# Token ranks by a scan along the tiles, a pick table shared between two engines, and gates made later

### Which function is being tuned?

```python
def _moe_ref(x, expert_emb, tau, w1, w2):
    xn = x / (np.linalg.norm(x, axis=-1, keepdims=True) + 1e-06)
    en = expert_emb / (np.linalg.norm(expert_emb, axis=-1, keepdims=True) + 1e-06)
    logits = xn @ en.T / tau
    expert_idx = np.argmax(logits, axis=1)
    probs = np.exp(logits - logits.max(-1, keepdims=True))
    probs /= probs.sum(-1, keepdims=True) + 1e-09
    gate_w = probs[np.arange(N), expert_idx]
    for e in range(E):
        mask = expert_idx == e
        h = np.maximum(x[mask] @ w1[e], 0.0)
        out[mask] = gate_w[mask, None] * (h @ w2[e])

def reference(x, state, ...):
    attn_out = _attn_ref(x, state)              # B, H, S + Ns, D
    x = attn_out rearranged to 4608 rows of 512
    x = _moe_ref(x, ...)
    h = x @ w_in
    return (h * np.clip(h + 3.0, 0.0, 6.0) / 6.0) @ w_out
```

### Which lines change?

The ranks now come from a running sum along the tiles, made by VectorE's scan for each expert (restarted by a zero in `same_expert` at the first tile), and two products: minus the rows from the own row on within the tile (`upto_bf` is the triangle minus one), plus the running sum added over all partitions. Two products of 8 columns give the counts. The one-hot table is laid out by expert and then tile. The masks and their making at the start are gone. ScalarE scales the second half of the pick table, and the gate's last two steps follow behind the token list.

```diff
@@ -89,8 +89,8 @@
         embT = sb("embT", [P, KD, E])
         ones_bf = sb("ones_bf", [P, P], BF16)
         before_bf = sb("before_bf", [P, P], BF16)
-        chunk_rows = 3
-        counts_mask = sb("counts_mask", [P, chunk_rows, TILES + 2, E], BF16)
+        upto_bf = sb("upto_bf", [P, P], BF16)
+        same_expert = sb("same_expert", [P, E, TILES], BF16)
         logits = sb("logits", [P, TILES, E])
         sumsq = sb("sumsq", [P, TILES, QUADS])
         token_words = sb("token_words", [P, TILES, 3], I32)
@@ -157,8 +156,9 @@
         r_e = r(TILES, E)
         r_first = r(TILES, E)
         r_rank = r(TILES, E)
-        r_oh_bf = r(TILES, E, dt=BF16)
-        r_cnt_bf = r(chunk_rows, P, dt=BF16)
+        r_oh = r(E, TILES, dt=BF16)
+        r_oh_bf = r_oh.rearrange("p e t -> p t e")
+        r_upto = r(E, TILES, dt=BF16)
         r_small = r(8, TILES)
         r_nt = r(6, E)
         r_nti = r(2, E, dt=I32)
@@ -396,15 +395,12 @@
             pool.affine_select(out=ident[:], in_=ident[:], compare_op=ALU.not_equal, fill=1.0, base=0,
                                pattern=[[-1, P]], channel_multiplier=1).then_inc(consts, 1)
             pool.memset(ones_bf[:], 1.0).then_inc(consts, 1)
-            pool.memset(sel_e, 1.0).then_inc(consts, 1)
             pool.memset(upto_e[:], 1.0).then_inc(consts, 1)
-            pool.wait_ge(consts, 5)
+            pool.wait_ge(consts, 4)
 
             pool.affine_select(out=before_bf[:], in_=ones_bf[:], compare_op=ALU.is_gt, fill=0.0, base=0,
                                pattern=[[1, P]], channel_multiplier=-1).then_inc(consts, 1)
 
-            pool.affine_select(out=sel_e, in_=sel_e, compare_op=ALU.is_equal, fill=0.0, base=0,
-                               pattern=[[-E, P // E], [-1, E]], channel_multiplier=1).then_inc(sel_made, 1)
             pool.affine_select(out=upto_e[:], in_=upto_e[:], compare_op=ALU.is_ge, fill=0.0, base=0,
                                pattern=[[1, E], [-1, E]], channel_multiplier=0).then_inc(consts, 1)
             pool.iota(rev_e[:], [[-1, E]], base=E, channel_multiplier=0,
@@ -419,14 +415,6 @@
                       channel_multiplier=1).then_inc(rows_made, 1)
             pool.iota(out_row[:, XTILES:TILES], [[0, TILES - XTILES]], base=0, channel_multiplier=0).then_inc(rows_made, 1)
             pool.wait_ge(rows_made, 2)
-            pool.wait_ge(mask_filled, chunk_rows)
-            for c in range(chunk_rows):
-
-                pool.affine_select(out=counts_mask[:, c, 0:TILES + 1], in_=counts_mask[:, c, 0:TILES + 1], compare_op=ALU.is_gt,
-                                   fill=0.0, base=-P * c, pattern=[[E, TILES + 1], [1, E]],
-                                   channel_multiplier=-1).then_inc(consts, 1)
-                pool.wait_ge(consts, 12 + c)
-                pool.tensor_copy(counts_mask[:, c, TILES + 1], counts_mask[:, c, XTILES]).then_inc(x_mask_made, 1)
 
             def lo_part(slot, c, whole):
 
@@ -685,22 +673,14 @@
             mm.then_inc(row_sums, 1)
 
             pe.wait_ge(onehot_made, 1)
-            oh = r_oh_bf.rearrange("p t e -> p (t e)")
-            for c in range(chunk_rows):
-                n = min(P, TILES * E - c * P)
-                mm = pe.matmul(PS[0:n, c, 0:P], oh[:, c * P:c * P + n], ones_bf[:], start=True, stop=True)
-            mm.then_inc(tile_counts, 1)
-            pe.wait_ge(tile_counts_sb, chunk_rows)
-            pe.wait_ge(x_mask_made, chunk_rows)
-            mm = pe.matmul(PS[:, 3, 0:TILES * E], before_bf[:], oh, start=True, stop=False,
-                           skip_group_check=True)
-            for c in range(chunk_rows):
-                n = min(P, TILES * E - c * P)
-                mm = pe.matmul(PS[:, 3, 0:(TILES + 2) * E], r_cnt_bf[0:n, c],
-                               counts_mask[0:n, c].rearrange("p t e -> p (t e)"), start=False,
-                               stop=(c == chunk_rows - 1), skip_group_check=True)
-            mm.then_inc(ranks_made, 1)
-
+            ranks = PS[:, 3, 0:E * TILES]
+            pe.matmul(ranks, upto_bf[:], r_oh.rearrange("p e t -> p (e t)"), start=True, stop=False)
+            pe.wait_ge(upto_made, 1)
+            pe.matmul(ranks, ones_bf[:], r_upto.rearrange("p e t -> p (e t)"), start=False, stop=True)
+            pe.matmul(PS[:, 2, 0:E], ones_bf[:], r_upto[:, :, TILES - 1], start=True, stop=True)
+            pe.matmul(PS[:, 2, E:2 * E], ones_bf[:], r_upto[:, :, XTILES - 1], start=True, stop=True).then_inc(ranks_made, 1)
+
+            pe.wait_ge(scaled_made, 1)
             for i in range(TILES):
                 if i % (TILES // 2) == 0:
                     pe.wait_ge(b_made, 2 * i // TILES + 1)
@@ -784,7 +764,7 @@
             def spare(count):
 
                 for _ in range(count):
-                    pe.matmul(PS[:, 7, 0:256], ones_bf[:], counts_mask[:, 0].rearrange("p t e -> p (t e)")[:, 0:256],
+                    pe.matmul(PS[:, 7, 0:256], ones_bf[:], same_expert[:].rearrange("p e t -> p (e t)")[:, 0:256],
                               start=True, stop=True)
 
             spare(18)
@@ -978,11 +958,8 @@
             act.activation(r_small[:, 1, XTILES + 1:TILES], PS[:, 3, 0:1], ACT.Sqrt).then_inc(row_norms, 1)
             act.wait_ge(lg_shifted, 1)
             act.activation(r_e, r_d, ACT.Exp).then_inc(lg_exp, 1)
-            act.wait_ge(tile_counts, 1)
-            for c in range(chunk_rows):
-                n = min(P, TILES * E - c * P)
-                act.activation(r_cnt_bf[0:n, c], PS[0:n, c, 0:P], ACT.Copy).then_inc(tile_counts_sb, 1)
-
+            act.wait_ge(eq_made, 1)
+            act.activation(r_A[:, :, 1], r_eq, ACT.Copy, scale=token_p[:, 0:1]).then_inc(scaled_made, 1)
 
             def load_rows(j, par, j4, first):
 
@@ -1113,12 +1090,6 @@
                     rows = slice(u * D, (u + 1) * D)
                     dve.tensor_copy(emb_bd[rows, k, h * E:(h + 1) * E], embT[rows, k]).then_inc(emb_ready, 1)
 
-            dve.wait_ge(sel_made, 1)
-            dve.tensor_reduce(sel_col[:], sel_e.rearrange("p j e -> p e j"), AX.X, ALU.add).then_inc(sel_made, 1)
-            dve.wait_ge(sel_made, 2)
-            for c in range(chunk_rows):
-                dve.tensor_copy(counts_mask[:, c, 0:TILES + 1], sel_col[:].unsqueeze(1).to_broadcast((P, TILES + 1, E)))\
-                    .then_inc(mask_filled, 1)
 
 
             dve.memset(one[:], 1.0).then_inc(one_made, 1)
@@ -1246,7 +1217,11 @@
                 dve.wait_ge(route_steps, steps[0])
 
 
-            dve.wait_ge(consts, 11 + chunk_rows)
+            dve.wait_ge(consts, 10)
+            dve.tensor_scalar(upto_bf[:], before_bf[:], -1.0, None, ALU.add)
+            dve.memset(same_expert[:], 1.0).then_inc(mask_made, 1)
+            dve.wait_ge(mask_made, 1)
+            dve.memset(same_expert[:, :, 0], 0.0).then_inc(mask_made, 1)
             dve.wait_ge(sq_done, 8 * B)
             dve.tensor_tensor(r_small[:, 0, 0:XTILES], sumsq[:, 0:XTILES, 0], sumsq[:, 0:XTILES, 1], ALU.add)\
                 .then_inc(sumsq_added, 1)
@@ -1268,20 +1243,21 @@
             dve.tensor_tensor(r_oh_bf, r_first, r_small[:, 5].unsqueeze(2).to_broadcast((P, TILES, E)), ALU.is_equal)\
                 .then_inc(onehot_made, 1)
 
+            dve.wait_ge(onehot_made, 1)
+            dve.wait_ge(mask_made, 2)
+            dve.tensor_tensor_scan(r_upto.rearrange("p e t -> p (e t)"), same_expert[:].rearrange("p e t -> p (e t)"),
+                                   r_oh.rearrange("p e t -> p (e t)"), 0.0, ALU.mult, ALU.add).then_inc(upto_made, 1)
             dve.wait_ge(lg_exp, 1)
             step(dve.tensor_reduce(r_small[:, 6], r_e, AX.X, ALU.add))
-            step(dve.tensor_scalar(r_small[:, 7], r_small[:, 6], 1e-9, None, ALU.add))
-            step(dve.reciprocal(gate, r_small[:, 7]))
-
 
             dve.wait_ge(ranks_made, 1)
-            step(dve.tensor_scalar(r_nti[:, 0], PS[:, 3, TILES * E:(TILES + 1) * E], 1.0, float(P - 1), ALU.max, ALU.add))
+            step(dve.tensor_scalar(r_nti[:, 0], PS[:, 2, 0:E], 1.0, float(P - 1), ALU.max, ALU.add))
             step(dve.tensor_scalar(r_nti[:, 1], r_nti[:, 0], 7, 7, ALU.logical_shift_right, ALU.logical_shift_left))
             step(dve.tensor_tensor(r_cum, upto_e[:], r_nti[:, 1].unsqueeze(1).to_broadcast((P, E, E)), ALU.mult))
             step(dve.tensor_reduce(r_nt[:, 0], r_cum, AX.X, ALU.add))
             step(dve.tensor_tensor(r_nt[:, 1], r_nt[:, 0], r_nti[:, 1], ALU.subtract))
 
-            step(dve.tensor_tensor(r_rank, PS[:, 3, 0:TILES * E].rearrange("p (t e) -> p t e", e=E),
+            step(dve.tensor_tensor(r_rank, PS[:, 3, 0:TILES * E].rearrange("p (e t) -> p t e", e=E),
                                    r_nt[:, 1].unsqueeze(1).to_broadcast((P, TILES, E)), ALU.add))
             step(dve.tensor_tensor(r_rank, r_rank, r_oh_bf, ALU.mult))
             step(dve.tensor_reduce(r_small[:, 5], r_rank, AX.X, ALU.add))
@@ -1292,8 +1268,8 @@
             shape = (P, TILES, SLOT_TILES)
```

(16 more changed lines are left out.)

### What did one profiled run look like?

One profiled execution on the slowest core, in us unless ns is written; L12 is line 12 of the kernel. 1 busy time (PEld: TensorE's weight loads), 2 busy tenths in 40 slices (PEclk: granted clock), 3 DMA queues, 4 the chain that ended last, 5 costly groups with the idle time before them and its releaser, 6 DMA issues.

```text
span 1385.7 us, 20517 instructions
## 1 busy us (share of the span) xinstructions
PE 1332.9 (96%) x6729; PEld 1097.5 (79%) x6730; DVE 544.4 (39%) x996; ACT 300.4 (22%) x625; POOL 420.9 (30%) x345
## 2 busy tenths in 40 slices
PE   7884999999999999979999999999999999999998
PEld 4663788888888888867888888888888888888887
DVE  6877122212222212243444344434444444444443
ACT  4763221222212212231121111211211112111111
POOL 3330774675883436756020020200200102001010
PEclk9996999999999999979999999999999999999999
DMA  7981778634553233442010010100100101001000
GB/s 246 340 302 54 248 223 288 195 70 136 179 187 126 101 103 127 153 153 76 1 61 0 1 61 0 39 22 0 61 0 18 43 0 61 0 0 46 1 31 16
DMA packets 59918, 130.52 MB, mean 94 GB/s; under 512 B 10640, under 2 KB 18896, under 8 KB 59888
## 3 DMA queue, kind: packets, MB, share of 16 engines
q1 hardware_dynamic: 36176, 72.33, 15.3%
q0 software_dynamic: 12000, 36.55, 8.7%
q10 hardware_dynamic: 11712, 21.24, 5.1%
HBM read 91.24 MB, written 38.85 MB: 94 GB/s over the span
## 4 chain that ended last, share of the span: by engine, by line
PE 91%; DMA 4%; DVE 3%; issue 1%; ACT 1%; SPq 0%; DVEq 0%; ACTq 0%
PE PS L858 27%; PE PS L868 27%; PE PS L735 15%; PE PS L766 15%; DMA work<-in_x_reads 3%; PE PS L759 3%; PE PS L723 1%; PE PS L839 1%; PE PS L604 1%; PE PS L562 1%; DVE work L1166 0%; DVE work L1300 0%; DMA work<-x_rows,slot_token 0%; PE PS L615 0%; PE PS L578 0%
## 5 line engine op out<-in xcount | busy, mean ns | idle before, releaser
L868 PE MATMUL PS<-weights,operands 128*128 128x512 f32 x1632 | 396.0, 391 | 1.1 <-DVE work L1369 0.9
L858 PE MATMUL PS<-operands,weights 128*128 128x512 f32 (+1 forms) x1728 | 395.9, 379 | 0.0
L858 PEld LDWEIGHTS PS<-operands,weights 128*128 128x128 f32 x1728 | 315.3, 189 | 61.7
L868 PEld LDWEIGHTS PS<-weights,operands 128*128 128x128 f32 x1632 | 304.2, 188 | 63.6 <-DVE work L1369 1.4
L528 POOL DMA_INDIRECT out<-work,sorted_words x32 | 31.4, 982 | 626.7 <-ACT work L1071 619.4
L1367 DVE TENSOR_SCALAR work<-PS 128x512 f32<-128x512 f32 (+1 forms) x144 | 95.3, 662 | 309.8 <-PE PS L858 309.8
L1065 ACT ACTIVATE operands<-work 128x512 fp32r<-128x512 f32 (+1 forms) x144 | 87.7, 609 | 590.2 <-DVE work L1369 590.2
L735 PE MATMUL PS<-weights,operands 128*128 x888 | 212.3, 395 | 1.1 <-DVE operands L1329 1.1
L766 PE MATMUL PS<-weights,operands 128*128 x888 | 212.1, 395 | 0.8 <-DVE operands L1340 0.8
L735 PEld LDWEIGHTS PS<-weights,operands 128*128 128x128 f32 x888 | 164.1, 188 | 34.7 <-issue 1.3
L766 PEld LDWEIGHTS PS<-weights,operands 128*128 128x128 f32 x888 | 164.1, 188 | 34.2 <-issue 1.1
(11 more groups left out here) (175 smaller groups left out, 806.9 us busy)
## 6 DMA issues: line engine op xcount, KB each, us to landing
raw_weights<-in_w SPq DMA_DIRECT2D x24, 512.0 KB, 3.5
work<-in_w SPq DMA_DIRECT2D x24, 512.0 KB, 3.4
y_slots<-work ACTq DMA_DIRECT2D x41, 256.0 KB, 2.2
x_slots<-work SPq DMA_DIRECT2D x39, 256.0 KB, 3.5
work<-x_slots ACTq DMA_DIRECT2D x39, 256.0 KB, 2.8
work<-in_x_reads SPq DMA_DIRECT2D x16, 577.0 KB, 6.4
work<-in_x_scores SPq DMA_DIRECT2D x16, 576.0 KB, 5.6
raw_weights<-in_w POOLq DMA_DIRECT2D x16, 512.0 KB, 4.6
```

What stands on the lines that cost most here:

```text
L858: mm = pe.matmul(PS[:, up_bank(s, f), 0:n], W[:, c0:c0 + P], y[k][:, 0:n], start=(k == 0 and y is yTh and w == W1H), stop=(k == KD - 1 and ...
L868: return pe.matmul(PS[:, 4 + t, :], g[f % 2][:, t * P:(t + 1) * P], W[:, c0:c0 + DM], start=(f == 0 and g is gh and w == W2H), stop=(f == ...
```

### How fast was the old version?

| what | value |
|---|---|
| median of 3 runs | 1385.88 us (1384.5 to 1388.0) |
| the profiled execution's own time | 1387.49 us |
| span of the profiled execution | 1385.7 us |
| PE busy | 1332.9 us (96%) |
| DVE busy | 544.4 us (39%) |
| ACT busy | 300.4 us (22%) |
| POOL busy | 420.9 us (30%) |
| chain that ended last | PE 91%, DMA 4%, DVE 3%, issue 1%, ACT 1% |
| PE busy in tenths, 40 slices | 7884999999999999979999999999999999999998 |
| PE clock in tenths, 40 slices | 9996999999999999979999999999999999999999 |

### What happened to the run time?

Change in run time: -0.19%.

The changed kernel takes 1382.44 us (median of 22 runs, 1380.68 to 1384.65), the kernel before 1385.22 us (22 runs, 1381.36 to 1388.08). The ratio is 0.9981, 95% interval 0.9973 to 0.9989: 2.6 us less, with an interval of 1.5 to 3.7 us. It is less than 0.3%, and it lies clear of no change. (The table of before had the median of its first 3 runs, 1385.88 us; the 22 runs were made side by side with the changed kernel.) The profiled execution of the changed kernel took 1383.01 us, its span is 1381.3 us.

A forecast was written before the change was run, and what follows sets the result against it. TensorE being almost gapless later, the attention stage and routing ahead of the first expert product were taken to count: 0.8 + 1.1 + 0.5 = 2.4 us, 1385.9 - 2.4 = 1383.5 us, range 1381.0 to 1386.3 in 8 of 10 cases.

The forecast's parts named there:

- The start's term: Before VectorE copies the first score maxima at 10.50 us: without mask work about 1.1 us sooner, 0.8 us carried.
- The routing's term: Between attention and first expert product: 1.1 us from one-hot to slot counts plus 0.5 us from the pick table.
- one-hot to slot counts: Routing, 119.46 to 122.08 us: a scan and four products replace count products and copies; 2.6 us become 1.5.
- the scan: Routing, VectorE's running sum over 272 elements: estimated at 0.45 to 0.8 us.
- handing half of the pick table to ScalarE: Routing: the token half (0.51 us) leaves VectorE; ScalarE does it under the next VectorE steps, at no new cost.
- the re-ordered tables: Routing: part of the strongest slower case, the scan running at half speed on them; with pipeline delay, 1387.5 us.
- The rival, GpSimd's early load: Start: first expert chunk asked for some 9 us sooner delays score loads; with slow scan 1387.5 us, no separate chance.

### Why was the prediction right?

It said 1383.5 us, 1381.0 to 1386.3, within 0.3% of the kernel before; measured were 1382.44 us and a ratio of 0.9981 (0.9973 to 0.9989). The forecast gain was 2.4 us, the measured one is 2.6 us (1.5 to 3.7). The forecast time was counted from the median of the first three runs, 1385.88 us; from the 1385.22 us of the 22 runs the same gain leads to 1382.8 us. The sum held, but not its terms: in the traces the start gave more than forecast and the routing less than half, together 1.8 us. That the total came within 0.2 us of the measured gain is in part luck.

**The main cause is the lighter start, and with it the start of VectorE's chain.** In the kernel before, VectorE made masks for the routing while TensorE's first scores were ready and waiting to be read; without the masks it copied the first maxima at 9.37 us and not at 10.50 us. With the mask work of VectorE and GpSimd put back, and so GpSimd's first weight load late again, and the new routing kept, the kernel took 1384.73 us, a ratio of 1.0001 (0.9986 to 1.0016) to the kernel before: the gain was gone. With twelve fills by VectorE put in at that place instead, and the load left early, the copy came 5.3 us later, the first long wait for a load began 5.02 us later and the kernel took 1387.98 us, 5.5 us more than the changed kernel, uncertain by some 2 us. So a delay there passes through the attention stage to the end, about one for one in the median. That the 1.1 us do so too is inferred from this larger delay. A single execution need not: with the first weight load held back, one began its first long wait 1.8 us later than the changed kernel's and was level with it at the end of the stage (107.49 against 107.33 us).

**The start's term was a little too small.** The prediction took 0.8 us of the 1.1, expecting that low TensorE clock and queueing loads would eat some. The lead was 1.13 us at the copy and 1.21 us at the first long wait (21.74 against 20.53 us); between the kernel with the masks back and the changed one it was 0.98 us there and 1.3 us at the end of attention (108.64 against 107.33 us). In these marks nothing was eaten. The products did run slowly at the start, as expected (four transposes took 1.13 us where later ones took 0.63 us, at a granted clock that reads 1.00), but they did so in both kernels.

**The routing's term was too large: 1.6 us forecast, 0.65 us in the traces** (20.10 against 19.45 us from the last square root to the token list). The two parts that had been counted came as said: one-hot to slot counts fell from 2.67 to 1.36 us, 1.3 us where 1.1 had been forecast, with the scan at 0.72 us inside the estimate of 0.45 to 0.8; and handing half of the pick table to ScalarE gave 0.39 us of the 0.51, the rest going to the signal by which VectorE starts it. The Trainium skill, in DVE: opcode table, instruction layouts, handler registers and perf-mode slots, Datapath and trigger behaviour, says that the built-in scan runs at half throughput; the trace agrees in kind, 0.72 us for 272 elements against 0.44 us for an elementwise step of that size. What failed is the step that was left out: the new order of the one-hot table, by expert and then tile, was taken as free. (The prediction named the re-ordered tables as a danger, but for the scan, whose 0.72 us were within the estimate.) Written 68 bytes apart, its 272 two-byte elements took 1.32 us where they had taken 0.44 us, and the product with it read that way 0.61 us where it had been 0.44 us: 1.05 us given back on the path. With only the order of writing changed, so that the output ran in memory order and one float32 input was read with a stride, the step took 0.64 us and the stretch 18.78 us.

**The rival, GpSimd's early load, was not a harm, and its share in the gain is open.** Its first weight load went out at 3.44 us and not at 13.21 us. The prediction feared that it would delay the first score loads, and with a slow scan gave 1387.5 us for that, without a working. The delay didn't come: TensorE began its first scores at 6.18 us, where it was 6.26 us before. Against a gain from moving its bytes speaks this: 2.87 MB of additional loads within the attention stage cost 7.5 us, so loads count there, but the stretch in which the DMA engines stay full begins at about 21 us (96% busy, against 45% and 52% in the kernel before from 9 to 13 and 13 to 17 us), and the early load comes out of the emptier stretch (though from 15 to 17 us that too is 83% busy). Sending a second chunk early as well left the time at 1382.98 us. For a gain speaks the median with the first load alone held back to 12 us: 1384.71 us, 2.3 us over the changed kernel and as high as with the whole old start put back. Its ratio is 0.9994 (0.9980 to 1.0007), so that the cost of holding the load lies anywhere from nothing to some 4 us. Its trace ends the attention stage at 107.49 us as in the changed kernel, but that execution was 3.9 us below the median. So a share of the early load in the gain, even a large one, is neither shown nor excluded.

**What the marks don't account for.** About 1.1 us from the start and 0.65 us from the routing make 1.8 us, inside the interval of 1.5 to 3.7 us but below its middle. The first two traces differ by 3.9 us at the end of attention, and 2.6 us of that is scatter: a kernel with the same instructions up to that point as the kernel before was there 2.6 us sooner. The clock goes with that scatter. In the trace of the kernel before the granted clock between 21 and 100 us is 0.94 on average, 0.98 in the changed kernel's, 1.00 in that with two early chunks; the attention stage from its first long wait took 89.49, 86.80 and 86.9 us. Behind the attention stage the clock went the other way: from the row copy behind the attention stage to the last square root of the row norms it was 0.90 before and 0.73 after, 4.33 against 5.24 us, which took back 0.9 us of the lead in that pair of traces. That the change makes such drops rarer, which would explain the rest, doesn't show in the clock of whole executions: 0.9847 on average over the 22 runs of the changed kernel and 0.9842 over 35 runs of the kernel before, where a line fitted through those 35 makes this difference worth 0.3 us. Another candidate is the long stretch from the first expert product to the end: 1243.2 us in the one trace of the kernel before, 1241.4 to 1242.6 us in the seven traces with the new routing. With a single trace of before this can't be told from scatter, and the rest stays open.

### What carries over to other kernels?

Work of a later stage that is parked "early, while nothing is going on" isn't free when it sits between a first product and the step that reads it; look at the first ten microseconds of the chain as at any other stretch, since a pipeline whose loads wait for earlier compute can pass a delay there on to the end, as it did here (5.3 us at the copy, 5.5 us in the time). Move such work to an engine or a stretch where the trace shows idleness. Moving a load from one stretch with room to another brought nothing that could be measured. Before one trace is set against another, look where each execution lies among the runs of its kernel: with the held load it was 3.9 us below the median, and its marks alone would have said that holding the load costs nothing. When a table is laid out anew for one consumer, price its producer too, and let the producer run through its output in memory order.

### What was not expected of the hardware?

- A VectorE comparison of 128x272 float32 into bf16 takes 0.44 us with contiguous output, 1.32 us with the 2-byte elements 68 bytes apart (3.2 ns more for each element), and 0.64 us when the output is contiguous and one float32 input is read with a stride of 32 bytes (0.7 ns more for each). The Trainium skill, Vector Engine (DVE) Microarchitecture Reference, Measured stream behaviour on trn2, gives such costs for 4-byte words, 2.50 to 2.51 ns against 1.054 ns for a column when the output steps by 24 words. The direction is that of this trace; the 2-byte write measured here is dearer (1.32 us for 272 elements are 4.9 ns for each).
- Reading PSUM with VectorE in the transposed order (float32, 136 bytes apart) cost nothing here: the sum of ranks and offsets is at 0.44 us in both kernels (119.78 to 120.23 us in the changed one).
- A fill of 128x280 bf16 that waited for the one before it took 0.48 us from start to start; three without such waits took 1.15 us in the kernel before.
- The attention stage ended 2.6 us apart in two executions with the same instructions up to there (111.23 and 108.64 us), more than the 1 us effects that are looked for in it; four executions with the new start ended it within 0.33 us (107.33 to 107.66 us). Marks in the trace showed the routing's 0.7 us where 12 runs of the time could not.
- The granted clock reads 1.00 from 13 to 17 us in the traces of the changed kernel and of the one with its first load held back, while the same four transposes at 15.3 and 15.6 us took 0.63 us in one and 1.09 us in the other. At the start of this program that record doesn't tell how fast the products run.
